# Two 64-row low-weight passes side by side in the first product of a feed-forward layer, and its square made in place

### What does this kernel compute?

```python
def reference(q, k, v, i_gate, f_gate, o_gate, moe_w_in, moe_w_out, moe2_w_gate, moe2_w1, moe2_w2):
    ...                                    # attention over 4 x 8 heads, 768 steps, 40 channels
    x = attn_out.transpose(0, 2, 1, 3).reshape(3072, 320)
    h = x @ moe_w_in                       # 320 x 2048
    r = np.maximum(h, 0.0)
    x2 = (r * r) @ moe_w_out               # 2048 x 320
    ...                                    # the expert of each token: relu(x2 @ w1[e]) @ w2[e]
```

### What was edited?

The tile `g` becomes another name of `relu`, so the square is made in place, and relu of f waits for `g_lo` of f - 2 rather than for the square. The freed room holds `xT_rest_hi`, a copy on rows 64 to 127 of the rest's high part, which ScalarE fills from the bank. For an even f the first product makes its seven passes with high weights and `win_lo` of the two full slices, and then two passes of 64 rows: the rest's low weights of f on rows 0 to 63, and those of f + 1 on rows 64 to 127, as the first pass into the other bank. An odd f then makes seven passes.

```diff
+    g = relu
...
-                act.copy(xT_rest[:, c // TB, t], bank_x[:, 2 * P:3 * P]).then_inc(xhi_done, 1)
+                act.copy(xT_rest[:, c // TB, t], bank_x[:, 2 * P:3 * P])
+                act.copy(xT_rest_hi[KR:P, c // TB, t], bank_x[KR:P, 2 * P:3 * P]).then_inc(xhi_done, 1)
...
-                        need(act, g_ready, m * NF + step - 1)
+                        if m == BLOCKS - 1 and step >= 1:
+                            act.wait_ge(last_glo, step)
+                        else:
+                            need(act, glo_ready, m * NF + step - 1)
...
-                need(pe, relu_ready, m * NF + f - 1)
                 cols = slice(f * P, (f + 1) * P)
-                ins = three(bank_h[f % 2][:, 0:BT], lambda j: xT_hi[:, blk, j, :], lambda j: xT_lo[:, blk, j, :],
-                            lambda r: xT_rest[0:r, blk, :], lambda j: win_hi[:, j, cols],
-                            lambda j: win_lo[:, j, cols], False)
+                dst = bank_h[f % 2][:, 0:BT]
+                if f % 2 == 0:
+                    need(pe, relu_ready, m * NF + f - 1)
+                terms = [(win_hi[:, j, cols], xT_hi[:, blk, j, :]) for j in range(2)] + [(win_lo[:, j, cols], xT_hi[:, blk, j, :]) for j in range(2)]
+                terms += [(win_hi[:, j, cols], xT_lo[:, blk, j, :]) for j in range(2)] + [(win_hi[:, 2, cols], xT_rest[:, blk, :])]
+                for n, (w, x) in enumerate(terms):
+                    ins = pe.matmul(dst, w, x, start=(n == 0 and f % 2 == 0), stop=(n == len(terms) - 1 and f % 2 == 1))
+                if f % 2 == 0:
+
+                    need(pe, relu_ready, m * NF + f)
+                    ins = pe.matmul(dst, win_lo[0:KR, 2, cols], xT_rest[0:KR, blk, :], start=False, stop=True)
+                    after_it = slice((f + 1) * P, (f + 2) * P)
+                    pe.matmul(bank_h[1][:, 0:BT], win_lo[KR:P, 2, after_it], xT_rest_hi[KR:P, blk, :], start=True, stop=False)
```

More of the change, by code:

```diff
@@ L141, in build @@
     acts_at = top[0]
-    xT_hi, xT_lo, xT_rest, relu, g, g_hi, g_lo = region(
+    xT_hi, xT_lo, xT_rest, relu, xT_rest_hi, g_hi, g_lo = region(
         ("xT_hi", (P, 2, 2, BT), F32R), ("xT_lo", (P, 2, 2, BT), F32R), ("xT_rest", (P, 2, BT), F32R),
-        ("relu", (P, 2, BT), F32), ("g", (P, 2, BT), F32), ("g_hi", (P, RING, BT), F32R), ("g_lo", (P, RING, BT), F32R),
+        ("relu", (P, 2, BT), F32), ("xT_rest_hi", (P, 2, BT), F32R), ("g_hi", (P, RING, BT), F32R), ("g_lo", (P, RING, BT), F32R),
     )
@@ L1349, in _ @@
         def _(pe):
[L1350 to L1358, removed]
             def keep_busy(dst, times, wide=1):
```

### Where does the old version spend its time?

One profiled execution on the slowest core, in us unless ns is written; L12 is line 12 of the kernel. 1 busy time (PEld: TensorE's weight loads), 2 busy tenths in 40 slices (PEclk: granted clock), 3 DMA queues, 4 the chain that ended last, 5 costly groups with the idle time before them and its releaser, 6 DMA issues.

```text
span 804.0 us, 16371 instructions
## 1 busy us (share of the span) xinstructions
PE 767.6 (95%) x5146; PEld 716.0 (89%) x5147; DVE 588.8 (73%) x1364; ACT 253.8 (32%) x520; POOL 431.9 (54%) x588
## 2 busy tenths in 40 slices
PE   7999999999999999999999999998999999999994
PEld 6779999999999999999999999997888999989983
DVE  5866647895896887887887787586876767687772
ACT  3344344344344235335335234444000112021330
POOL 3859775555556545645655543357200355247893
PEclk9799999999999999999999999999999999999998
DMA  9788552334334333433333100545310162416650
GB/s 185 137 178 224 108 126 50 60 60 89 61 60 87 62 60 60 88 59 63 65 60 58 57 1 3 199 130 162 107 48 20 30 211 85 137 47 179 186 154 23
DMA packets 152564, 75.96 MB, mean 94 GB/s; under 512 B 107983, under 2 KB 146383, under 8 KB 152496
## 3 DMA queue, kind: packets, MB, share of 16 engines
q1 hardware_dynamic: 140304, 49.12, 29.8%
q10 hardware_dynamic: 9120, 17.30, 7.4%
q0 software_dynamic: 3072, 8.68, 2.9%
HBM read 63.15 MB, written 13.18 MB: 95 GB/s over the span
## 4 chain that ended last, share of the span: by engine, by line
PE 34%; issue 24%; DVE 21%; POOL 12%; ACT 4%; POOLq 1%; DVEq 0%; ACTq 0%
PE bank_h L1357 9%; PE bank_o L1513 8%; POOL expert_w L566 5%; PE bank_b L1425 5%; DVE terms L979 3%; DVE g L911 2%; POOL g_lo L642 2%; PE bank_c L1430 2%; POOL out_dram L657 2%; PE bank_o L1620 2%; DVE state L1141 2%; DVE decay L1071 2%; DVE probs L1078 2%; PE bank_c L1417 1%; PE bank_h L1593 1%
## 5 line engine op out<-in xcount | busy, mean ns | idle before, releaser
L642 POOL TENSOR_TENSOR g_lo<-g,g_hi 128x128 fp32r<-128x128 f32 x333 | 190.1, 598 | 152.3 <-ACT g_hi L726 152.2
L566 POOL TENSOR_TENSOR expert_w<-raw,expert_w 128x1024 fp32r<-128x1024 f32 (+2 forms) x48 | 105.2, 2217 | 110.8 <-ACT expert_w L696 110.7
L726 ACT CAST g_hi<-g 128x384 fp32r<-128x384 f32 x128 | 66.1, 516 | 244.9 <-DVE g L911 233.5
L1513 PE MATMUL bank_o<-wout_hi,g_hi 128*128 128x320 f32 x384 | 128.1, 334 | 4.3 <-POOL g_lo L642 3.1
L1513 PE MATMUL bank_o<-wout_hi,g_lo 128*128 128x320 f32 x384 | 119.0, 310 | 0.0
L1513 PE MATMUL bank_o<-wout_lo,g_hi 128*128 128x320 f32 x384 | 118.6, 309 | 0.0
L696 ACT CAST expert_w<-raw 128x1024 fp32r<-128x1024 f32 (+2 forms) x48 | 44.2, 980 | 186.3 <-PE bank_h L1597 126.5
L1620 PE MATMUL bank_o<-expert_w,hT_hi 128*128 (+1 forms) x432 | 97.8, 315 | 2.5 <-POOL expert_w L566 1.4
L911 DVE TENSOR_TENSOR g<-relu 128x384 f32<-128x384 f32 x128 | 77.2, 603 | 9.9 <-ACT relu L808 9.4
L979 DVE SCALAR_TENSOR_TENSOR terms<-x,gate_cols 128x320 f32<-128x320 f32 x144 | 82.1, 621 | 0.0
L1513 PEld LDWEIGHTS bank_o<-wout_hi,g_hi 128*128 128x128 f32 x384 | 72.6, 189 | 10.3 <-POOL g_lo L642 5.7
(11 more groups left out here) (280 smaller groups left out, 1596.1 us busy)
## 6 DMA issues: line engine op xcount, KB each, us to landing
forget_bc<-forget_rows SPq DMA_DIRECT2D x44, 256.0 KB, 4.6
raw<-in_moe_w_dram ACTq DMA_DIRECT2D x12, 512.0 KB, 3.7
raw<-in_moe_w_dram ACTq DMA_DIRECT2D x12, 480.0 KB, 6.7
ex_x<-regions SPq DMA_DIRECT2D x28, 192.0 KB, 2.3
q_in<-in_q_dram SPq DMA_DIRECT2D x24, 160.0 KB, 3.2
k_in<-in_k_dram SPq DMA_DIRECT2D x24, 160.0 KB, 3.9
v_in<-in_v_dram SPq DMA_DIRECT2D x24, 160.0 KB, 4.3
o_in<-in_o_gate_dram SPq DMA_DIRECT2D x24, 160.0 KB, 4.3
```

The lines of the kernel that those rows point to most:

```text
L566: ins = pool.tensor_tensor(lo[:, here], raw[0:rows, slot, here], hi[0:rows, here].bitcast(F32), ALU.subtract)
L642: ins = pool.tensor_tensor(g_lo[:, r, here], g[:, s, here], g_hi[:, r, here].bitcast(F32), ALU.subtract)
L726: act.copy(g_hi[:, r, :], g[:, s, :]).then_inc(ghi_ready, 1)
L1513: ins = pe.matmul(bank_o[j][:, 0:DM], part[:, r, t], w[:, f, :], start=(f == 0 and n == 0), stop=(f == NF - 1 and n == 2))
```

### How fast was the old version?

| what | before |
|---|---|
| time, median of three (lowest to highest) | 807.36 us (806.31 to 807.71) |
| profiled execution: its time, its span | 805.78 us, 804.0 us |
| TensorE busy with passes, share of the span | 767.6 us, 95% |
| VectorE, GpSimd, ScalarE busy | 588.8, 431.9, 253.8 us |
| TensorE busy from 190 to 285 us, of 95 us | 93.20 us, granted clock 1.00 |
| first passes of second products, idle before them | 4.3 us, 3.1 of it for g_lo |
| chain that ended last: TensorE, issue, VectorE, GpSimd | 34%, 24%, 21%, 12% |

### Faster or slower?

The edit cost 1.4% of the run time.

The changed kernel takes 818.33 us as the median of four runs (813.46 to 819.71), the kernel before 806.84 us beside it: 1.0139 times as long, 95% interval 1.0107 to 1.0171. It is slower by about 11.2 us.

A forecast was written before the change was run, and what follows sets the result against it. TensorE was taken as the bound in the feed-forward blocks. 50 x 0.26 - 14 x 0.175 = +10.5 us, less some 2 us of waits, plus a few tenths, gave +8.5: 816 us, 806 to 822 in 8 cases of 10.

The forecast's parts named there:

- 2 us taken off for waits: TensorE in the feed-forward blocks: its waits for g_lo and probs take up some 2 us of the added 10.5 us.
- Going in costs 0.19 us, going out 0.24 us: Around each 64-row pair in the first product: 0.09 + 0.10 us entering, 0.24 us leaving, together 0.43 against 0.175 saved.
- The rival: Ahead of the scores: three semaphore waits make the 0.25 us gap, not the rows; ends at 796 us; faster given 0.14.
- 0.26 us lost per pair in 50 pairs: First product, pairs without scores right behind: 0.43 us of switching against 0.175 saved, 50 x 0.26 us lost.
- 14 x 0.175 us: Steps 2 and 12 of seven blocks: scores follow at once, the switch is already paid, each pair gains 0.175 us.
- The added copy is off the path nearly always: a few tenths: ScalarE's added copy: said, jointly with the earlier wait for relu, to cost a few tenths of a us.
- The earlier wait for relu is off the path: Earlier wait for relu: nearly always off the path, a few tenths of a us jointly with the added copy.
- TensorE is the bound; its time counts nearly one for one: Eight feed-forward blocks: TensorE over 95% busy, waiting in short pieces only, so its time counts nearly one for one.

### Why the time came out as forecast, and why the sum behind it did not hold

**The main cause.** The change made the kernel slower by 1.39% (818.33 against 806.84 us) through two costs of like size. One is the copy of 64 rows that ScalarE makes for each tile of x ahead of the signal to VectorE: with that copy taken out of the changed kernel it took 811.65 us, 0.64% over the kernel before. The copy lasts 0.26 us, and 24 of them are 6.2 us; VectorE's wait for the split of x grew from 42.5 to 48.0 us, and TensorE's passes waited 2.5 us in seven places ahead of a block's first pass, where they had not waited before. The other is the switch to passes of 64 rows: with nothing but the pairs changed the kernel took 810.38 us, 0.52% over the kernel before. The 0.75% that the copy makes out and these 0.52% leave 0.12% for the square in place, which cannot be told from nothing.

**The direction and the time** (816 us forecast, slower) were right, but the sum met the time by chance: the switch of rows was priced, with 2 us taken off for waits, at 8.5 us where 4.2 were measured, and the copy, which made up for it, at almost nothing where it cost some 6.

**"Going in costs 0.19 us, going out 0.24 us": right in sum.** In the changed kernel the weight load of a pair waits 0.25 us, the pair starts 0.26 us after the last full pass where 0.175 is usual, the next pass 0.37 us after it, and the one after that 0.25 us where 0.145 is usual: about 0.39 us for 0.43 forecast, of which 0.09 fall ahead of the pair and 0.30 behind its start. The rival, by which the 0.25 us gap belonged to the semaphore waits ahead of the scores, has fallen: the pair of the changed kernel has the same 0.25 us gap, and with its two passes made on full rows, at the same place behind the same wait, the gap was gone from the list of waits. With a pass of 64 rows for each f alone the load waited 0.25 us at 125 of 128 switches and the kernel took 831.2 us. The Trainium skill says on its page TensorEngine Tiling (Array Packing), under Key Properties, that a change of the tiling mode drains TensorE; the 0.25 us of idle load agree with it.

**"0.26 us lost per pair in 50 pairs": the step that was mis-sized.** Only 19 of the 50 have full passes with hidden loads behind them; these lose 0.22 us. In 31, transposes or short products of the attention follow; the distances from the last full pass to their end grew by 0.31 to 0.38 us, and with the pass saved the loss there is 0.16 us. With 14 x 0.175 us gained this makes 6.7 us where 10.5 were forecast. With the pairs alone 4.2 us were measured, and the changed kernel with its two passes made on full rows (811.9 us) was, by the ratios to the kernel before, 5.3 us faster than the changed one.

**"The added copy is off the path nearly always: a few tenths": wrong.** The forecast gave no reason for it; ScalarE is busy for 32% of the span only, which makes it look free. But the copy stood in front of a semaphore that VectorE waits for once in each tile, 48.0 us in all, and TensorE waits for VectorE in turn: 13.4 us of waits in these blocks with the copy, 10.2 without it. It cost some 6 us (3 to 9 by the intervals). That it is its place ahead of the signal that costs, and not the copy as such, is argued from these waits: no run made the copy behind the signal.

**"The earlier wait for relu is off the path": right.** ScalarE waited 0.3 us for `g_lo` ahead of relu in the whole changed kernel.

**"TensorE is the bound; its time counts nearly one for one": wrong.** With all 128 low-weight passes of the rest left out, 22.4 us of TensorE's time, the passes of the first product ran from 50.5 to 541.1 us, where the kernel before has them from 50.2 to 540.7 us, although that run carried the copy too; by the medians it took 812.96 us, and the kernel with the same buffers and copy and all its passes 813.24. The time came back as 13.9 us more of waits for VectorE and GpSimd and as 18 us more at the lower clock. In the other direction a part counts: a pass of 64 rows for each f, 35 us by the expected distances, took 18 us more than that kernel with the same buffers and copy (23 in the blocks of the profiled executions). The forecast had set aside 2 us for such waits.

**What stays open.** The lower clock has a part in the loss which no run parted from the rest. From 95 to 500 us the profiled execution of the changed kernel had 17 us at 1.2 GHz against 3 us before, worth at most 7 us; with the pairs alone, with the buffers and copy alone, and with the whole change without the copy it had 7 to 8 us. So of the 6.5 us by which the blocks of the changed kernel's profiled execution are longer than those without the copy (501.0 against 494.5), up to 5 us can be time at the lower clock. The fastest execution of the changed kernel, at a mean granted clock of 0.982, took 813.46 us, and executions of the kernel before at 0.981 to 0.982 took 806.9 to 808.0 us: by this one execution some 6 of the 11 us remain at an equal clock.

Further 3.8 us were lost in the changed kernel's profiled execution before the first pass of the feed-forward blocks. The granted clock was 0.76 in its first 50 us against 0.86 before: it stood at 1.00 up to 16 us in both, fell while TensorE had little to do (busy for 1.18 us from 16 to 20 us in both), and stayed at 1.2 GHz for about 24 us, against 14 before. It was 0.76 with the buffers and copy alone and without the copy too, 0.83 with the pairs alone and 0.86 with the two passes on full rows, with a 64-row pass for each f and with the low-weight passes of the rest left out, which all carried the copy: it goes with no part of the change that was parted. How often such a start comes in the kernel before was not looked at, and the medians hold it in shares that are not known.

### What carries over to other kernels?

Two half-row passes side by side replace two full passes only on paper: price the way in and the way out (here 0.39 us for a saving of 0.175), and let several of them, or work that is of half rows anyway, share one switch. Before adding an operation to an engine that is idle two thirds of the time, look for the semaphore behind it and who waits there: 24 copies of 0.26 us ahead of a signal cost some 6 us. An engine at 95% need not be the only bound: leaving its work out altogether shows what a saving there is worth, and here 22 us of it were worth nothing.

### What did the runs show of the hardware?

A pair of 64-row passes starts within 0.01 us and overlaps fully, but 0.39 us are lost around it when full passes follow, 0.31 to 0.38 when short ones do, and nothing when passes of 40 rows follow.

In the changed kernel TensorE's granted clock fell four times between 95 and 500 us, each time shortly after a wait of TensorE, so that such a wait may cost twice. The TensorE timeline of the changed kernel, where the clock falls at about 170 us, and the same wait in the kernel before:

```profile
166.83 0.34 PE L1454 MATMUL bank_h<-xT_rest,win_hi 128*128 128x384 f32 x1
168.08 1.98 PE L1420 MATMUL bank_b<-vw,probs 128*128 128x41 f32 x16 [0.91 <-DVE probs L1083]
169.89 1.54 PE L1425 MATMUL bank_c<-state,qT 104*128 104x82 f32 x8
171.16 0.61 PE L1517 MATMUL bank_o<-wout_hi,g_hi 128*128 128x320 f32 x1
171.57 0.47 PE L1517 MATMUL bank_o<-wout_lo,g_hi 128*128 128x320 f32 x1
...
162.96 1.98 PE L1425 MATMUL bank_b<-vw,probs 128*128 128x41 f32 x16 [0.34 <-DVE probs L1078]
```

TensorE was idle for 0.91 us and the clock fell in the 24 short passes behind it; its passes of 320 columns then last 0.47 us where 0.31 is usual. In the same step of the kernel before, the idle time was 0.34 us and the clock stayed at 1.00. What the pass that an odd f no longer makes would have saved here was lost in this wait. A wait alone does not settle it: two more waits of 0.9 us in the changed kernel, at 235 and 365 us, had no fall behind them, and with a pass of 64 rows for each f the clock fell three times between 95 and 500 us with no wait over 0.25 us just ahead. With the low-weight passes of the rest left out, more waits (25.3 us against 11.4) and more time at the lower clock (21 us against 3) came together; that the one brings the other is argued from such places and was not tried by itself.
